# Attention of three batches beside three blocks of 384 tokens instead of two

**Profile.** How to read it: one execution, slowest core, us unless ns; L and a number is a source line. 1 busy time by engine, 2 the same in 40 slices (tenths; PEclk the granted TensorE clock), 3 DMA queues, 4 the chain that set the end, 5 groups by cost and what they waited for, 6 DMA issues and landing times.

```text
span 1189.6 us, 18351 instructions
## 1 busy us (share of the span) xinstructions
PE 1127.4 (95%) x6612; PEld 1045.5 (88%) x6612; DVE 590.7 (50%) x1260; ACT 531.4 (45%) x1105; POOL 503.7 (42%) x392
## 2 busy tenths in 40 slices
PE   5876999999999999998799999999999999999998
PEld 3664999998799889996699999999889999999986
DVE  5885466655676776676422433224632233322332
ACT  4775555555466666664322323223442233322323
POOL 2463657467455675575323322323223242222321
PEclk9996999999999999999999999999999999999999
DMA  5632535445344453331321211222132222122211
GB/s 138 179 100 59 148 106 150 125 113 149 114 122 136 139 137 108 107 95 67 98 71 54 89 54 53 62 64 89 36 117 61 72 71 67 42 69 72 71 36 53
DMA packets 184057, 109.88 MB, mean 92 GB/s; under 512 B 64864, under 2 KB 163168, under 8 KB 183968
## 3 DMA queue, kind: packets, MB, share of 16 engines
q1 hardware_dynamic: 181536, 108.12, 31.9%
q10 hardware_dynamic: 2432, 0.59, 0.2%
HBM read 103.88 MB, written 4.79 MB: 91 GB/s over the span
## 4 chain that ended last, share of the span: by engine, by line
PE 51%; DVE 2%; ACT 1%; issue 1%; DMA 0%; SPq 0%; ACTq 0%
PE psum L1056 34%; PE psum L943 17%; DVE u_sp L708 1%; DMA out<-out_sb 0%; DVE xs L784 0%; ACT wo_sp L829 0%; PE psum L1039 0%; PE psum L1024 0%; DVE sq_sum L769 0%; DVE x_t L779 0%; ACT u_sp L836 0%; ACT out_sb L929 0%; DVE pt_lo L723 0%; DVE u_raw L799 0%; SPq L610 0%
## 5 line engine op out<-in xcount | busy, mean ns | idle before, releaser
L1056 PE MATMUL psum<-xs,gv_sp 128*128 128x384 f32 x3456 | 635.4, 340 | 0.0
L1056 PEld LDWEIGHTS psum<-xs,gv_sp 128*128 128x128 f32 x3456 | 593.7, 188 | 1.6
L633 POOL TENSOR_TENSOR gv_sp<-raw,gv_sp 128x1024 fp32r<-128x1024 f32 x96 | 230.3, 2399 | 366.6 <-ACT gv_sp L822 366.5
L640 POOL TENSOR_TENSOR wo_sp<-raw,wo_sp 128x512 fp32r<-128x512 f32 x96 | 132.2, 1380 | 176.8 <-ACT wo_sp L829 176.8
L708 DVE TENSOR_TENSOR u_sp<-u_raw,u_sp 128x384 fp32r<-128x384 f32 (+1 forms) x96 | 133.5, 1392 | 121.8 <-ACT u_sp L836 121.5
L914 ACT ACTIVATE th<-psum 128x384 f32<-128x384 f32 x144 | 70.8, 491 | 241.2 <-PE psum L1056 241.1
L791 DVE SCALAR_TENSOR_TENSOR th<-th,psum 128x384 f32<-128x384 f32 x144 | 79.3, 551 | 187.3 <-ACT th L914 187.0
L943 PE MATMUL psum<-wo_sp,u_sp 128*128 128x512 f32 x648 | 159.8, 405 | 12.1 <-DVE u_sp L708 12.0
L943 PEld LDWEIGHTS psum<-wo_sp,u_sp 128*128 128x128 f32 x648 | 122.9, 191 | 45.3 <-DVE u_sp L708 16.1
L943 PE MATMUL psum<-u_sp,wo_sp 128*128 128x384 f32 x864 | 159.7, 340 | 3.1 <-POOL wo_sp L640 2.9
L943 PEld LDWEIGHTS psum<-u_sp,wo_sp 128*128 128x128 f32 x864 | 148.1, 188 | 4.3 <-issue 3.6
(11 more groups left out here) (77 smaller groups left out, 765.2 us busy)
## 6 DMA issues: line engine op xcount, KB each, us to landing
raw<-in_moe_w_gate SPq DMA_DIRECT2D x96, 256.0 KB, 3.0
raw<-in_moe_w_val SPq DMA_DIRECT2D x96, 256.0 KB, 3.4
raw<-in_moe_w_out SPq DMA_DIRECT2D x96, 256.0 KB, 2.9
cum_bc<-cum_scratch SPq DMA_DIRECT2D x32, 288.0 KB, 4.0
cum_tail<-cum_scratch SPq DMA_DIRECT2D x32, 144.0 KB, 3.3
v_raw<-in_v SPq DMA_DIRECT2D x32, 128.0 KB, 2.5
q_raw<-in_q SPq DMA_DIRECT2D x30, 128.0 KB, 2.5
k_raw<-in_k SPq DMA_DIRECT2D x30, 128.0 KB, 2.4
```

Source lines behind the costliest of these rows:

```text
L633: nc.gpsimd.tensor_tensor(gv_sp[n % GV_RING][:, LO, :, :, :].rearrange(flat), raw_tiles("gv", n), gv_sp[n % GV_RING][:, HI, :, :, :].rearr ...
L640: nc.gpsimd.tensor_tensor(wo_sp[n % WO_RING][:, LO, :], raw_tiles("wo", n), wo_sp[n % WO_RING][:, HI, :].bitcast(FP32), ALU.subtract).then ...
L1056: mm = nc.tensor.matmul(psum[:, bank, 0:W], w_sp[:, w, int(g), kt, :], x_sp[:, x, kt, c * W:(c + 1) * W], start=kt == 0 and (w, x) == PASS ...
```

**Timings so far.**

| | before |
|---|---|
| median of 3 runs | 1190.96 us (1189.56 to 1191.55) |
| profiled execution, its own time | 1191.45 us |
| its span | 1189.6 us |
| TensorE busy | 1127.4 us (95%) |
| VectorE, ScalarE, GpSimd busy | 590.7, 531.4, 503.7 us |
| mean granted TensorE clock | 0.987 |

**Reference program.**

```python
def _attn_ref(q, k, v, s):
    scores = scale * np.matmul(q, k.transpose(0, 1, 3, 2))
    cum = np.cumsum(np.maximum(s, 0.0), axis=-1)
    bias = -(cum[:, :, :, None] - cum[:, :, None, :])
    scores = np.where(causal, -1000000000.0, scores + np.minimum(bias, 0.0))
    attn = np.exp(scores - np.max(scores, axis=-1, keepdims=True))
    attn = attn / (np.sum(attn, axis=-1, keepdims=True) + 1e-09)
    return np.matmul(attn, v)

x = attn_out.transpose(0, 2, 1, 3).reshape(2304, 512)
# MLP 1, with the norm ahead of it; MLP 2 is the same without the norm, with weights of its own
xn = x / np.sqrt(np.mean(x * x, axis=-1, keepdims=True) + 1e-06) * rms_g
g = xn @ w_gate
x = (g / (1.0 + np.exp(-g)) * (xn @ w_val)) @ w_out
```

**Patch.** The block of 768 tokens in the middle is cut in two: blocks of 384, 384, 384, 384 and 768 tokens instead of 384, 384, 768 and 768. One batch of attention is woven into each of the first three blocks, where before the first had one batch and the second had two. The fourth block of 384 tokens uses the eight banks and the wide buffers, of which the splits of `u` now touch only the columns in use. One branch in the waits for free PSUM banks is new, for a block of one half with eight banks.

```diff
-    BLOCK_HALVES = (1, 1, 2, 2)
-    BLOCK_FIRST = (0, 1, 2, 4)
-    STAGE1 = 2
+    BLOCK_HALVES = (1, 1, 1, 1, 2)
+    BLOCK_FIRST = (0, 1, 2, 3, 4)
+    STAGE1 = 3
...
-    done_by = {0: 2 * BATCH_PAIRS, 1: 4 * BATCH_PAIRS}
+    done_by = {t: (t + 2) * BATCH_PAIRS for t in range(STAGE1)}
...
+            elif bank >= accs(before) and m == 0:
+                eng.wait_ge(u_done, q0[ph])
             elif bank >= accs(before):
...
-                nc.vector.tensor_tensor(us[:, LO, :], u_raw(ph)[:, f, :], us[:, HI, :].bitcast(FP32), ALU.subtract
+                nc.vector.tensor_tensor(us[:, LO, 0:halves(ph) * W], u_raw(ph)[:, f, 0:halves(ph) * W], us[:, HI, 0:halves(ph) * W].bitcast(FP32), ALU.subtract
...
-                nc.scalar.activation(u_sp(ph, f)[:, HI, :], u_raw(ph)[:, f, :], ACT.Copy).then_inc(u_hi_done, 1)
+                nc.scalar.activation(u_sp(ph, f)[:, HI, 0:halves(ph) * W], u_raw(ph)[:, f, 0:halves(ph) * W], ACT.Copy).then_inc(u_hi_done, 1)
```

**After the run.** The edit cost 0.86% of the run time.

The changed kernel takes 1200.42 us (median of 5 runs, 1198.66 to 1203.97) against 1191.51 us before (also of 5 runs). By the medians that is 8.9 us slower; by all runs together it is 1.0086 times the time before, 95% interval 1.0065 to 1.0107. Its profiled execution took 1200.04 us, with a span of 1198.2 us (before 1189.6).

A forecast was written before the change was run, and what follows sets the result against it. TensorE was taken to bound the kernel, with its work unchanged; its idle time was to go from 21 to 30 us, less 1 or 2, so 7 to 9 us more: 1198 us, range 1188 to 1206.

The forecast's parts named there:

- TensorE bounds the kernel and its work stays the same: Around the change TensorE is busy for all or nearly all the time; halves, matmuls and attention pairs stay as many.
- The sum of idle time, by blocks: TensorE idle 7.0 + 14.0 = 21 us before, 7 + 6 + 6 + 11 = 30 after, less 1 or 2: 7 to 9 more.
- Thinner attention isn't cheaper: Attention matmuls beside the first and second block cost 0.14 and 0.13 us each, so spreading them makes none cheaper.
- the 1 to 2 us allowed: Idle TensorE time taken off the sum for attention waits that thin out when attention is spread: 1 or 2 us.
- An end before two halves costs 11 us and one before a single half 6: Idle TensorE time at one-half block ends: three prepare one half, one prepares two, now after a block without attention.
- The fifth pass over the weights hides behind TensorE: The added pass over the weights, 90 us of GpSimd per block, was to hide behind TensorE.
- The other side, 1185 us: Thinning removes the second block's two-batch waits, the end before 768 tokens runs freely, added ends cost 2 us; faster 0.17.

**Why the prediction was right.**

It forecast 1198 us, in a range of 1188 to 1206 us, and 1200.42 us was measured, 8.9 us more than before. **The main cause is the ends of the small blocks.** There, in the down projection of a block's second MLP, VectorE splits `u` and also prepares the next block, while GpSimd subtracts the low part of `w_out`. The subtractions of the two engines don't run side by side: one of VectorE's took 1.44 us behind GpSimd's and 0.49 us without it. VectorE falls behind, and TensorE waits, 20.4 us in these down projections against 12.1 us before. With GpSimd's subtraction cut to 8 of 512 columns in both kernels (but for the first three tiles), the changed one took 1173.82 us and the one before 1172.82: 1.0 us of the 8.9 us is left. How much of this edit's effect is VectorE's and how much GpSimd's own time wasn't tried apart; in the changed kernel's trace, of the 20.4 us of waits, 18.3 us were ended by VectorE and 2.0 us by GpSimd.

The slow subtractions do this only together with the preparation. In the fourth block's first MLP, where nothing is prepared, they also took 1.44 to 1.65 us each, and TensorE waited 0.6 us in the down projection; in its second MLP, where two halves (of 384 tokens each) are prepared, 9.5 us. With the blocks in another order (384, 384, 768, 384, 384 tokens) the last one prepares nothing, and there TensorE waited 0.6 us in the second MLP too. With VectorE's reciprocals and scalings, about half of its work in the preparation, cut to 8 of 384 columns from the second block on, the changed kernel took 1191.37 us and the one before 1184.91, still 6.5 us apart.

- **TensorE bounds the kernel and its work stays the same.** Right: 6612 matmuls before and after, and the block of 768 tokens in the middle had no idle TensorE time.
- **The sum of idle time, by blocks: 7 + 14 = 21 us before, 7 + 6 + 6 + 11 = 30 us after, less 1 or 2.** Measured 7.2 + 5.2 + 5.2 + 10.2 = 27.8 us, or 6.9 us more. Reading the price of an end from the two ends that the old kernel had, one with one half to prepare and one with two, was enough, though the 6 isn't worked out from its rows: the two waits that it names for such an end are 1.2 + 2.9 = 4.1 us.
- **What the sum left out.** TensorE also counts as busy for longer: 749.7 us before and 752.7 us after, from the first block to the start of the last. The fourth block has 155.2 us, for work that takes 150.65 us in half of a block of 768 tokens. Part of these 4.5 us is the clock. From 888.0 to 891.4 us, behind a wait of 3.66 us, the granted clock was 0.50, its lower level (1.2 GHz), and the 18 matmuls from 888.12 us took 5.96 us, where 18 of the same kind at the upper level took 4.36 us. The old kernel has such a stretch too, where it prepares two halves beside a small block (18 matmuls in 6.01 us), so this isn't what sets the two apart. The rest of the 4.5 us isn't taken apart.
- **Thinner attention isn't cheaper.** Right per matmul (96.0 us for 751 attention matmuls in the second and third block after, 0.128 us each, against 97.5 us for 752, 0.130 each, in the second block before, if the rest of each block is put at 150.65 us). But spreading it was worth more than the 1 to 2 us allowed. With the block cut and the attention left in two blocks, the kernel took 1207.62 us, 13 to 17 us more than before; the change as a whole took 1200.42, so the spreading returns 5 to 7 us. Of the cut's loss 10.7 us are idle TensorE time, against 30 - 21 = 9 in the sum, and 5.4 us longer busy time, which the sum didn't have; the spreading takes 3.9 us of the idle time away again. The forecast had the loss and the return both too small, and they offset each other: that the total came within 2.4 us is in part luck.
- **An end before two halves costs 11 us and one before a single half 6.** About right as idle time, too little as time. Without attention, the fourth block, with two halves to prepare, was idle for 10.2 us, and two blocks with one half to prepare, in kernels with the blocks cut or ordered otherwise, for 6.5 and 4.8 us; they took 165.4, 160.8 and 157.2 us, against 150.65. With blocks of 384, 384, 768, 384 and 384 tokens, where one of the five halves is prepared beside the longer down projection of 768 tokens, the kernel took 1199.07 us, 8.6 us less than with the block of 768 tokens last and the attention in the same two blocks.
- **The fifth pass over the weights hides behind TensorE.** Half right. Beside the gate and value steps it does: TensorE waited 0.8 us for gate weights in the whole span. In the down projection it doesn't: GpSimd's subtraction of `w_out` is what stretches VectorE's. The sum came out all the same because the waits that were read from the old kernel's ends already held it.
- **The other side, 1185 us,** held that the old waits came from two batches of attention in one block, and that the added ends would cost 2 us each. Thinning did take 3.9 us of idle time away, but the second and third block were still idle for 5.2 us each and the fourth for 10.2 us.

**What to carry to other kernels.**

A smaller block brings its end with it: price an end by what the helper engines must do in the same microseconds, not by their busy share over the span (VectorE was at 52% and GpSimd at 50% here). Look in the timeline for an operation that takes two or three times its shortest duration, and at what the other engine does at that moment; here cutting GpSimd's subtraction for `w_out` short took 18.4 us off the kernel before, twice what the change of blocks cost. A stretched operation costs time only where the queue behind it is full: 1.44 us fitted into a step of 2.1 us until the preparation came on top. Preparing the next block beside the down projection of 768 tokens was free (TensorE was busy for all of the 300.7 us), so if small blocks are needed, an order that moves preparation from beside a small block to beside a large one is worth trying; here it was worth 8.6 us.

**What the hardware showed.**

VectorE and GpSimd shut each other out when VectorE's operation has two inputs in SBUF and GpSimd subtracts there. VectorE's subtraction of 128x384 took 0.49 us alone and 1.44 us when it began 0.26 us behind GpSimd's of 128x512, ending 0.40 us after it; its scaling with two such inputs took 1.62 us at 871.41 us, where GpSimd ran for 1.66 us from 870.96, against 0.60 us in the mean in the kernel before. It holds the other way round too: GpSimd's subtraction at 870.96 us, 0.02 us behind one of VectorE's (0.56 us), took those 1.66 us, where most took 1.27 to 1.30 us. The reciprocal, with one input, took its 2.5 us whether GpSimd subtracted or not. The Trainium skill says this on the page "SBUF — State Buffer", in the section "Summary: rules for kernel authors": when VectorE has two SBUF inputs while GpSimd's operation reads SBUF, the second to issue "fully blocks until the first finishes". The trace agrees: VectorE's end, 863.59 us, is GpSimd's end, 863.19 us, plus 0.40 us, near the 0.49 us that the operation takes alone.
